# Low parts of the gate weights by TensorE and ScalarE in pass 0, and a later start of the next unit's weight split

### What is the reference?

```python
def _attn_ref(q, k, v, a_re, a_im):            # 4 batches, 8 heads, 768 steps, 48 wide
    mag = np.sqrt(a_re * a_re + a_im * a_im)
    scale = np.minimum(mag, 0.999) / (mag + 1e-06)
    a_re_n, a_im_n = (a_re * scale, a_im * scale)
    for t in range(S):                         # a recurrence with a complex decay
        new_re = ar * S_re - ai * S_im
        new_im = ar * S_im + ai * S_re
        kv = np.einsum('bhd,bhe->bhde', k[:, :, t], v[:, :, t])
        S_re, S_im = (new_re + kv, new_im)
        y[:, :, t] = np.einsum('bhd,bhde->bhe', q[:, :, t], S_re)

def _moe_ref(x, w_gate, w_val, w_out, rms_g):  # 3072 tokens, 384 wide, 1536 hidden
    rms = np.sqrt(np.mean(x * x, axis=-1, keepdims=True) + 1e-06)
    xn = x / rms * rms_g
    g = xn @ w_gate
    silu = g * (1.0 / (1.0 + np.exp(-g)))
    return silu * (xn @ w_val) @ w_out

def _moe2_ref(x, expert_emb, tau, w1, w2):     # 8 experts, 384 to 1024 to 384, one for each token
    expert_idx = np.argmax(xn @ en.T / tau, axis=1)
    h = np.maximum(x[mask] @ w1[e], 0.0)
    out[mask] = gate_w[mask, None] * (h @ w2[e])
```

### What was edited?

It has four parts.

1. The low parts of the gate weights. The step `split` of thirds becomes `high`, `split` and `low` of 18 pieces (third n, row block kk). ScalarE writes the high part of a piece (`high`), TensorE makes `landing * g - high` in PSUM by two products, with `diag(g)` in float32 and with minus the identity in the fast type (`split`), and ScalarE copies that out as the low part (`low`). VectorE has no part in it. Pieces 0 to 13 are made in pass 0, where the products of `warm` are gone from the levels; pieces 14 to 17 in pass 1, levels 1 to 4.
2. The orders of SyncE's queue follow: thirds 3, 4 and 5 are issued earlier, and `w_out` goes before `decays(3)`.
3. `rotate` is cut in two: `sines` (ScalarE) and `rotate` (VectorE or GpSimd). In pass 1 `own 1` stands ahead of both rotations, and in pass 0 `sines 0` ahead of the first output.
4. In the experts, pieces 0 to 3 of the next unit's weights stand behind blocks f = 4, 5, 6 and 7.

```diff
+PIECES_AHEAD = 14
 ZERO_STEPS = [
...
-    ("lev", "turn", 10), ("lev", "turn", 11), ("next", "signs", 0), ("lev", "first", 1),
+    ("wts", "split", 0), ("lev", "turn", 10), ("lev", "turn", 11), ("next", "signs", 0), ("lev", "first", 1), ("wts", "split", 1), ("wts", "low", 0),
...
-    ("lev", "turn_back", 0), ("pre", "rotate", 0), ("pre", "own", 1), ("glu", "gate", 8),
-    ("lev", "turn_back", 1), ("pre", "rotate", 1), ("lev", "output", 0), ("lev", "output", 1), ("lev", "products", 0), ("glu", "gate", 9),
+    ("lev", "turn_back", 0), ("pre", "own", 1), ("glu", "gate", 8),
+    ("lev", "turn_back", 1), ("pre", "sines", 0), ("pre", "rotate", 0), ("lev", "output", 0), ("lev", "output", 1), ("pre", "sines", 1), ("pre", "rotate", 1), ("lev", "products", 0), ("glu", "gate", 9),
...
+            times_g = [hid[:, NF - 2:NF, :].rearrange("p f t -> p (f t)")[:, kk * P:(kk + 1) * P] for kk in range(KC)]
+            minus = sb(a, "minus", [P, P], F32R)
...
                         if n >= 3:
-                            sp.wait_ge(sm["wlo_ready"], n - 2)
+                            sp.wait_ge(sm["wlo_ready"], (n - 2) * KC)
...
                     queries_and_keys(1)
+                    third(3)
                     decays(2)
-                    third(3)
                     third(4)
+                    third(5)
                     queries_and_keys(2)
                     values(1)
-                    third(5)
+                    sp.wait_ge(sm["wlo_ready"], 2 * 3 * KC)
+                    sp.dma_start(wo_sb[:, :, :], w_out.rearrange("(f p) d -> p f d", p=P)).then_inc(sm["wo_loaded"], 16)
                     decays(3)
-
-                    sp.wait_ge(sm["wlo_ready"], 2 * KC)
-                    sp.dma_start(wo_sb[:, :, :], w_out.rearrange("(f p) d -> p f d", p=P)).then_inc(sm["wo_loaded"], 16)
...
-                                dve.wait_ge(sm["whi_ready"], x + 1)
-                                for kk in range(KC):
-                                    ins = w.scalar_tensor_tensor(out=(wg_lo, wv_lo)[x % 2][:, kk, part], in0=landing[x % 3][:, kk, :],
-                                                                 scalar=gcol[:, kk:kk + 1], in1=(wg_hi, wv_hi)[x % 2][:, kk, part].bitcast(F32),
-                                                                 op0=ALU.mult, op1=ALU.subtract)
-                                ins.then_inc(sm["wlo_ready"], 1)
...
+                                for kk in range(KC):
+                                    s.activation(times_g[kk], ident[:, :], ACT.Copy, scale=gcol[:, kk:kk + 1]).then_inc(sm["scales_ready"], 1)
+                                s.activation(minus[:, :], ident[:, :], ACT.Copy, scale=-1.0).then_inc(sm["scales_ready"], 1)
...
+                            elif step == "high":
+                                n, kk = divmod(x, KC)
+                                act.wait_ge(staged[n % 3], (n // 3 + 1) * 16)
+                                s.activation((wg_hi, wv_hi)[n % 2][:, kk, part], landing[n % 3][:, kk, :], ACT.Copy, scale=gcol[:, kk:kk + 1]
+                                             ).then_inc(sm["whi_ready"], 1)
+                            elif step == "low":
+                                act.wait_ge(sm["wdiff_ready"], x + 1)
+                                s.activation((wg_lo, wv_lo)[n % 2][:, kk, part], (pGV[x % 2] if x < PIECES_AHEAD else pO)[:, 0:THIRD], ACT.Copy).then_inc(sm["wlo_ready"], 1)
...
+                            if step == "split":
+                                pe.wait_ge(staged[n % 3], (n // 3 + 1) * 16)
+                                pe.wait_ge(sm["whi_ready"], x + 1)
+                                if x > PIECES_AHEAD:
+                                    pe.wait_ge(sm["wlo_ready"], x)
+                                elif x >= 2:
+                                    pe.wait_ge(sm["wlo_ready"], x - 1)
+                                mm.matmul((pGV[x % 2] if x < PIECES_AHEAD else pO)[:, 0:THIRD], times_g[kk], landing[n % 3][:, kk, :], start=True, stop=False)
+                                mm.matmul((pGV[x % 2] if x < PIECES_AHEAD else pO)[:, 0:THIRD], minus[:, :], (wg_hi, wv_hi)[n % 2][:, kk, part],
+                                          start=False, stop=True).then_inc(sm["wdiff_ready"], 1)
...
-                            if not last_ and f % 2 == 1:
-                                weights_hi(*next_, pieces[f // 2:f // 2 + 1])
+                            if not last_ and f >= NF2 - EARLY:
+                                weights_hi(*next_, pieces[f - NF2 + EARLY:f - NF2 + EARLY + 1])
```

More of the change, by code:

```diff
@@ L110 @@
     ("quotients", 0), ("quotients", 1), ("tangent", 0), ("double", 0), ("angle", 0), ("phase", 0), ("tangent", 1), ("double", 1), ("angle", 1),
-    ("own", 0), ("phase", 1), ("rotate", 0), ("own", 1), ("clear", 1), ("rotate", 1))]
+    ("own", 0), ("phase", 1), ("sines", 0), ("rotate", 0), ("own", 1), ("clear", 1), ("sines", 1), ("rotate", 1))]
 ZERO_STEPS = [
     ("lev", "turn", 0), ("lev", "turn", 1), ("lev", "turn", 2), ("lev", "turn", 3), ("lev", "turn", 4), ("lev", "turn", 5), ("lev", "first", 0),
-    ("lev", "turn", 6), ("lev", "turn", 7), ("next", "squares", 0), ("lev", "turn", 8), ("lev", "turn", 9),
@@ L120 @@
-    ("lev", "level", 4), ("pre", "double", 0), ("pre", "tangent", 1), ("pre", "double", 1), ("pre", "angle", 0), ("lev", "warm", WARM_TURNS),
-    ("lev", "level", 5), ("pre", "phase", 0), ("pre", "angle", 1), ("lev", "warm", WARM_TURNS),
+    ("wts", "high", 0), ("lev", "turn", 6), ("lev", "turn", 7), ("next", "squares", 0), ("wts", "high", 1), ("lev", "turn", 8), ("lev", "turn", 9),
+    ("wts", "split", 0), ("lev", "turn", 10), ("lev", "turn", 11), ("next", "signs", 0), ("lev", "first", 1), ("wts", "split", 1), ("wts", "low", 0),
@@ new lines @@
+    ("wts", "high", 2), ("wts", "high", 3),
+    ("lev", "level", 0), ("next", "squares", 1), ("wts", "low", 1), ("wts", "split", 2), ("wts", "split", 3), ("wts", "low", 2), ("wts", "high", 4), ("wts", "low", 3), ("wts", "high", 5),
+    ("next", "signs", 1), ("next", "abs", 0), ("next", "abs", 1), ("pre", "roots", 0), ("pre", "roots", 1),
+    ("lev", "level", 1), ("pre", "sums", 0), ("wts", "split", 4), ("wts", "split", 5), ("wts", "low", 4), ("wts", "high", 6), ("wts", "low", 5), ("wts", "high", 7),
@@ new lines @@
+    ("lev", "level", 2), ("pre", "sums", 1), ("pre", "recip", 0), ("wts", "split", 6), ("wts", "split", 7), ("wts", "low", 6), ("wts", "high", 8), ("wts", "low", 7), ("wts", "high", 9),
+    ("lev", "level", 3), ("pre", "quotients", 0), ("pre", "recip", 1), ("pre", "quotients", 1), ("pre", "tangent", 0), ("wts", "split", 8), ("wts", "split", 9),
+    ("wts", "low", 8), ("wts", "high", 10), ("wts", "low", 9), ("wts", "high", 11),
+    ("lev", "level", 4), ("pre", "double", 0), ("pre", "tangent", 1), ("pre", "double", 1), ("pre", "angle", 0), ("wts", "split", 10), ("wts", "split", 11),
@@ L122 @@
+    ("wts", "low", 10), ("wts", "high", 12), ("wts", "low", 11), ("wts", "high", 13),
+    ("lev", "level", 5), ("pre", "phase", 0), ("pre", "angle", 1), ("wts", "split", 12), ("wts", "split", 13), ("wts", "low", 12), ("wts", "low", 13),
     ("lev", "level", 6), ("pre", "phase", 1), ("pre", "own", 0), ("pre", "own", 1), ("lev", "turn_back", 0), ("lev", "turn_back", 1),
-    ("emb", "names", 0), ("lev", "output", 0), ("lev", "output", 1), ("lev", "products", 0), ("lev", "state", 0), ("pre", "rotate", 0), ("pre", "rotate", 1),
@@ L137 @@
-    ("lev", "level", 3), ("pre", "tangent", 0), ("pre", "tangent", 1), ("pre", "double", 0), ("pre", "double", 1), ("glu", "gate", 4), ("wts", "split", 4),
-    ("lev", "level", 4), ("pre", "angle", 0), ("pre", "angle", 1), ("glu", "gate", 5), ("wts", "split", 5),
+    ("lev", "level", 0), ("next", "signs", 1), ("pre", "roots", 0), ("pre", "roots", 1), ("wts", "high", 14), ("glu", "gate", 0), ("glu", "gate", 1), ("pre", "sums", 0),
+    ("lev", "level", 1), ("pre", "sums", 1), ("wts", "high", 15), ("wts", "high", 16), ("wts", "split", 14), ("glu", "gate", 2), ("wts", "low", 14), ("pre", "recip", 0),
@@ L139 @@
+    ("lev", "level", 2), ("wts", "high", 17), ("pre", "quotients", 0), ("wts", "split", 15), ("glu", "gate", 3), ("wts", "low", 15), ("pre", "recip", 1), ("pre", "quotients", 1),
+    ("lev", "level", 3), ("pre", "tangent", 0), ("pre", "tangent", 1), ("pre", "double", 0), ("pre", "double", 1), ("wts", "split", 16), ("glu", "gate", 4), ("wts", "low", 16),
+    ("lev", "level", 4), ("pre", "angle", 0), ("pre", "angle", 1), ("wts", "split", 17), ("glu", "gate", 5), ("wts", "low", 17),
     ("lev", "level", 5), ("pre", "phase", 0), ("glu", "gate", 6),
```

45 lines of the change are left out of this document (19 added, 26 removed).

### What does the profiler show before the change?

One profiled execution on the slowest core, in us unless ns is written; L12 is line 12 of the kernel. 1 busy time (PEld: TensorE's weight loads), 2 busy tenths in 40 slices (PEclk: granted clock), 3 DMA queues, 4 the chain that ended last, 5 costly groups with the idle time before them and its releaser, 6 DMA issues. The chain is left out here.

```text
span 1314.6 us, 46105 instructions
## 1 busy us (share of the span) xinstructions
PE 1178.3 (90%) x19969; PEld 1029.0 (78%) x19969; DVE 786.6 (60%) x1569; ACT 595.6 (45%) x1291; POOL 358.1 (27%) x345
## 2 busy tenths in 40 slices
PE   2675799999999999999999999999978899999995
PEld 1454677878787887879787878878858899999995
DVE  5887967485757658574767567262116555555553
ACT  4456464545545554635555564433222343333342
POOL 7222251323333150413333330200003122222221
PEclk9879699999999999999999999999998999999998
DMA  6204230111112030211111010000006434333311
GB/s 156 46 7 102 61 99 23 39 39 39 39 24 47 9 68 9 51 27 38 39 33 39 21 32 9 14 15 2 13 13 186 169 136 142 132 132 131 134 36 29
DMA packets 153380, 78.35 MB, mean 60 GB/s; under 512 B 130715, under 2 KB 144571, under 8 KB 153200
## 3 DMA queue, kind: packets, MB, share of 16 engines
q1 hardware_dynamic: 144800, 59.04, 16.9%
q0 software_dynamic: 4384, 11.88, 3.1%
q10 hardware_dynamic: 4016, 4.73, 1.0%
HBM read 66.15 MB, written 11.06 MB: 59 GB/s over the span
## 5 line engine op out<-in xcount | busy, mean ns | idle before, releaser
L947 PE MATMUL pO<-wo_sb,hid 128*128 128x384 f32 x576 | 206.1, 494 | 5.6 <-issue 3.5
L622 DVE TENSOR_TENSOR hid<-silu,pGV 128x256 f32<-128x256 f32 x144 | 60.0, 417 | 178.7 <-ACT silu L766 178.7
L947 PEld LDWEIGHTS pO<-wo_sb,hid 128*128 128x128 f32 x576 | 101.8, 190 | 61.9 <-issue 7.8
L766 ACT ACTIVATE silu<-pGV 128x256 f32<-128x256 f32 x144 | 55.2, 384 | 199.7 <-PE pGV L935 197.9
L933 PE MATMUL pGV<-xT_hi,wg_hi 128*128 128x256 f32 x432 | 139.1, 322 | 1.0 <-DVE hid L622 0.9
L863 PEld LDWEIGHTS pG<-QT,KT 96*32 96x32 f32 x7680 | 81.0, 113 | 62.8 <-issue 50.9
L934 PE MATMUL pGV<-xT_lo,wg_hi 128*128 128x256 f32 x432 | 122.9, 285 | 3.0 <-issue 3.0
L863 PE MATMUL pG<-QT,KT 96*32 96x16 f32 x7680 | 90.4, 187 | 39.0 <-DVE qcs L576 33.0
L1258 ACT ACTIVATE h_hi<-pH 128x256 fp32r<-128x256 f32 x128 | 49.1, 384 | 166.5 <-PE pH L1203 166.5
L935 PE MATMUL pGV<-xT_hi,wv_lo 128*128 128x256 f32 x432 | 122.8, 284 | 1.6 <-issue 1.6
L935 PE MATMUL pGV<-xT_hi,wg_lo 128*128 128x256 f32 x432 | 123.1, 285 | 0.0
(11 more groups left out here) (214 smaller groups left out, 3029.8 us busy)
## 6 DMA issues: line engine op xcount, KB each, us to landing
w_sb<-in_moe_w SPq DMA_DIRECT2D x18, 1536.0 KB, 10.4
re<-in_a_re SPq DMA_DIRECT2D x24, 192.0 KB, 2.9
im<-in_a_im SPq DMA_DIRECT2D x24, 192.0 KB, 3.5
qin<-in_q SPq DMA_DIRECT2D x24, 192.0 KB, 2.8
kin<-in_k SPq DMA_DIRECT2D x24, 192.0 KB, 3.6
vin<-in_v SPq DMA_DIRECT2D x24, 192.0 KB, 3.5
routed_rows<-x ACTq DMA_DIRECT2D x24, 192.0 KB, 1.9
wo_sb<-in_moe_w_gate SPq DMA_DIRECT2D x3, 768.0 KB, 5.5
```

The costliest lines, as they stand in the source:

```text
L622: w.tensor_tensor(hid[:, f, :], act_g[f % 2], pGV[f % 2][:, TOKS:2 * TOKS], ALU.mult).then_inc(sm["h_ready"], 1)
L766: s.activation(act_g[f % 2], pGV[f % 2][:, 0:TOKS], ACT.Silu).then_inc(sm["act_ready"], 1)
L947: ins = mm.matmul(pO[:, 0:HD], hid[:, f, s_ * P:(s_ + 1) * P], wo_sb[:, f, :], start=(f == 0), stop=(f == NF - 1))
```

### How fast was the old version?

| what | us |
|---|---|
| median of 3 runs | 1320.89 |
| the profiled execution, its own time | 1316.3 |
| its span, from first to last instruction | 1314.6 |
| TensorE busy | 1178.3 (90%) |
| VectorE busy | 786.6 (60%) |
| ScalarE busy | 595.6 (45%) |
| GpSimd busy | 358.1 (27%) |
| mean granted TensorE clock | 0.968 |

### What did the forecast say?

VectorE was taken to set the pace in the levels of passes 0 and 1. Terms +2.2 + 0 - 3.9 - 9.7 - 5.6 = -17.0 us gave 1299.3 from the profiled 1316.3, put at 1300.6; range 1289 to 1311.

### Faster or slower?

Change in run time: -1.2%.

The changed kernel takes 1303.68 us (median of 6 runs, 1299.01 to 1305.15) against 1319.48 us for the kernel before (6 runs of the same job, 1312.24 to 1321.72). The ratio is 0.9883 with a 95% interval of 0.9853 to 0.9913: faster by 15.8 us by the medians, 12 to 19 us by the interval. The forecast was 1300.6 us with a change of -17.0; the time lies in the range. The profiled execution took 1299.01 us with a span of 1297.3, 17.3 less than before, at a mean clock of 0.98 instead of 0.968.

A forecast was written before the change was run, and what follows sets the result against it.

The forecast's parts named there:

- Pieces ahead of level 0: Pass 0: two pieces ahead of level 0 are on the path, +2.2 us, between 1 and 3.5.
- The other twelve at nothing: Pass 0: twelve pieces, two behind each level, cost 0; bounds -1 to +7 us, level 6 the tight place.
- High parts off the turn phase: Pass 1 turn phase: two high parts leave ScalarE's turn copies, -3.9 us; lower end 2.2, TensorE's wait.
- Low parts off VectorE: Levels of pass 1: four low parts (8.3 us) and a 1.4 us wait leave VectorE, -9.7 us; upper end 12.5.
- The disturbance itself: Levels of pass 1: 2.8 us of GpSimd's delay to VectorE stays, moving to updates that take the low parts' place.
- Rival (c): GpSimd's disturbance (12.5, not 9.7) and phase wait go, pass 0's turn phase loses only 1: 1295.6 us; chance 0.17.
- Rival (a): Pass 1: gates behind pieces reach Silu and VectorE 1.1 to 2.4 us later in four levels: 1305.5 us; chance 0.17.
- Rival (b): Pass 0: pieces uncovered, 37 us net at half clock against 19.2 gained: slower, fully so 1335 us; chance 0.04.
- The clock: Sign of a right forecast: a granted clock near 1.0 in the levels of both passes.
- Orders at nothing: Pass 1's new order of own and rotations counts 0, since what waited for `own 1` was not TensorE.
- Experts: First tile of the experts: pieces behind blocks 4 to 7 remove TensorE's stall, -5.6 us, bounds 4 to 6.5.
- Rival (d): Experts: four blocks in a row delay the second product about 0.3 us in all 16 tiles: 1305.6 us; chance 0.06.

The follow-up runs named there:

- e7: The changed kernel with its third part undone (sines, rotations and own in the old order): 1299.20 us, ratio 0.9861 to the kernel before.
- e11: The changed kernel with the old order of sines, rotations and own in both passes, in a later job: 1298.97 us, ratio 0.9841 to the kernel before.
- e1: The kernel before with only the fourth part (pieces behind blocks 4 to 7 of the experts): 1314.56 us, ratio 0.9970.
- e2: The changed kernel with the fourth part undone, so weights and orders alone: 1307.07 us, ratio 0.9914 to the kernel before.
- e4: The changed kernel with no pieces ahead of level 0: 12 in pass 0, six in pass 1: 1305.08 us, ratio 0.9903 to the kernel before.
- e3: The kernel before without the ten warm products in the levels of pass 0, nothing in their place: 1321.48 us, ratio 1.0014.
- e6: The kernel before with high parts of thirds 0 to 2 written in pass 0, low parts still on VectorE in pass 1: 1315.80 us, ratio 0.9972.
- e5: The kernel before with thirds 0 to 2 split by ScalarE and VectorE in pass 0 instead of pass 1: 1322.81 us, ratio 1.0029.
- e8: The changed kernel run again unchanged, in another job: 1301.63 us, ratio 0.9871 to the kernel before.
- e9: The changed kernel with only the sines of pass 0 back behind the state: 1302.68 us, ratio 0.9866 to the kernel before.

### Why was the prediction right, point by point?

The stages of the six profiled executions whose weights and experts are the changed ones (the first, e7 to e11), their mean against the one of before. The column "same code again" is the stage in another profiled run that has this stage as before: e1 for the passes, e2 for the experts.

| stage | before | same code again | after, mean | change | predicted |
|---|---|---|---|---|---|
| first turn of pass 0 to level 0 | 12.3 | 13.1 | 14.3 | +2.0 | +2.2 |
| level 0 of pass 0 to start of pass 1 | 53.8 | 55.7 | 55.5 | +1.8 | 0 |
| start of pass 1 to its level 0 | 16.0 | 16.0 | 13.4 | -2.6 | -3.9 |
| levels of pass 1, to its first own | 55.8 | 55.9 | 45.3 | -10.4 | -9.7 |
| end of pass 1 | 16.3 | 18.0 | 17.4 | +1.1 | 0 |
| start of pass 2 to start of pass 12 | 728.3 | 732.6 | 727.4 | -0.9 | 0 |
| experts, first product to last row | 288.9 | 288.7 | 282.7 | -6.3 | -5.6 |

They add up to -15.3 us, beside -15.8 by the medians. The spans of the six are 17.3 us shorter on average; what the table leaves out makes the difference (the start, pass 12 and the routing behind it, and 1.7 us behind the last row). Three changes are clear of what the same code does: the turn phase of pass 1, its levels, and the experts. The other four are not, or only in part.

- Pieces ahead of level 0: right, and e4 shows that they are on the path (12.3 us again without them). The size is known only to about 1 us, since the same code took 12.3 and 13.1.
- The other twelve at nothing: wrong by about 1.2 us. The levels of pass 0 take 43.3 us in the kernel before, e1 and e3, and 44.5 on average in the six. The pieces are covered where VectorE outlasts them, and show where it doesn't. In the changed kernel VectorE waits 0.90 us ahead of level 5 and 0.25 ahead of level 6, the tight place that was named, for products that stand behind pieces. The remaining 0.6 us of the table's line lies at the end of pass 0, inside what the same code does there. Pass 1 starts between 2.4 and 4.5 us later than before, 3.2 on average, where at most 3 was said.
- High parts off the turn phase: the right mechanism, mis-sized. The two of them took 3.9 us of ScalarE, but only 2.7 was on the path, as e6 and every later profile show; the lower end (2.2, the wait of the earlier trace rows) was nearer than the instructions' sum.
- Low parts off VectorE: right to 0.7 us, and in part by luck, because two things that the sum took at nothing cancel. VectorE's timelines of the kernel before and the changed kernel, in the levels of pass 1: the undisturbed work of four low parts is 8.0 us, and it went (four times 2.0 from start to start; the sum had 8.3). The wait of 1.4 us for a high part went too, as in the sum. New waits behind Silu came, 2.0 us, which the sum didn't have. And the low parts' disturbance by GpSimd, 2.9 us, went without coming back in sum, which it didn't have either. Together that is 10.2 us, less 0.1 by which the other instructions became slower: the 10.1 us between 55.8 and 45.7.
- The disturbance itself: forecast to stay, and half right. Take the time by which VectorE's instructions in the levels outlast the shortest of their form; wherever it is over 0.2 us, the instruction overlaps one of GpSimd. It was 2.9 us on the low parts and 7.5 on all others before, 10.3 in all. After the change it is 7.6, and 6.4 in e11. So the updates did take up delay, as forecast, but other instructions lost as much. In e5, where one low part left, it stayed (10.4 in all). The rule of the Trainium skill (SBUF — State Buffer, Who interferes with whom) agrees at these places: 1.50, 1.48 and 1.49 us against 0.68 for the same update, and 4.28 against 2.08 us for a low part in e5. Rival (c) counted on the disturbance going, and is right in this point; the new waits hid it from the sum. Of its other two points, the phase wait of 0.98 us went too, but waits ahead of levels 5 and 6 came in its place, and the turn phase of pass 0 lost 2 us and not 1.
- Rival (a), TensorE taking over in pass 1: with four pieces it shows as waits of VectorE behind Silu, 2.7 us in all in the levels of the changed kernel (0.67, 0.15 and 1.86) and 4.3 in e8, where the kernel before had one of 0.67. So it took back 2.0 us or more of a term for which the sum had nothing, within the bound of 1.2 us for each piece. In e4 it takes more than what level 0 gained.
- Rival (b), pieces uncovered: price found at most 3.8 us in pass 0 in all, the two ahead of level 0 among them, not 37.
- The clock: not as said. It was 1.0 from 40 to 60 us but 0.66 from 60 to 80, and 0.83 from 120 to 140. The sum didn't rest on it. Of the signs that were named for a wrong forecast one was there, VectorE idle behind Silu.
- Orders at nothing: wrong in a small thing. That what waited for `own 1` was not TensorE was right. That a step moved ahead costs nothing was not looked at: GpSimd's share of it falls beside the last level's updates (1.2 us there). About +3 us by the medians, most of it without a cause shown.
- Passes 2 to 11 at nothing: not settled. In the five profiled executions with the old weight split (before, e1, e3, e5, e6) they take 728.3 to 734.9 us, in the eight with the new one 726.5 to 728.5. The profile of before is the lowest of the five, so a change of up to 4 us may lie there that the table doesn't show. What makes it wasn't tested.
- Queues: right. No wait of ScalarE or TensorE on a landing `wo_sb` is in the changed kernel's levels.
- Experts: right in place and size in the trace, -6.3; e1 alone shows 5.1 in its trace and 1.6 to 6.3 by its times. Rival (d) fell: the tiles stay 17.63 us apart.

So the total is near the forecast with several small terms off in both directions: the terms for the three clear stages were right in place, and that their errors and the unforeseen terms nearly cancel is luck. The version that beats both kernels is e11: the change without its third part, 1298.97 us, ratio 0.9841.

### What carries over to other kernels?

Where one engine is busy for all of a stretch, moving its work earlier in time pays nothing if it is as busy there (e5); giving the same work to two engines that idle paid 10 us in the levels of pass 1, at a price of up to 4 us in pass 0. A step that hides on its engine can still sit on the path by what is queued behind it, so put it where the engine with the most slack reads it next. When one party of a port conflict leaves a place, look at what moves in: in e5 only the undisturbed duration was gained. But add the disturbance up over the whole stage, since in the changed kernel what moved up came free of it elsewhere. And before a term of 1 or 2 us is read from two profiles, look at how far that stage moves in two profiles of the same code.

### What was not expected?

- A clock of about 0.66 in the levels of pass 0, although TensorE was busy 17.09 of the 20 us before and 14.47 in them; warm products, real pieces or nothing in the place gave 0.50 to 0.59, 0.66 to 0.74 and 0.55 over all profiled executions. So in this stretch the warm products held the clock no better than nothing did, and real pieces only a little. None of the three changed the mean of the stage by more than 2 us; VectorE was busy about 19 of the 20 us in each.
- TensorE idles of 1.2 to 2.2 us at the end of pass 0 that the profile ends with "issue", behind no other engine (2.18 in the row above). All profiled executions but one have such an idle; in e9 the longest is 0.29 us. What they wait for wasn't tested.
- The same kernel's pass 1 took 75.2 us in one profiled execution and 78.8 in another (e8), with clocks of 0.91 in place of 1.0 from 140 to 180 us. And the kernel before and e1, with the same passes, differ by 4.3 us from pass 2 to pass 12. One profile doesn't settle a term of 2 us, and here only the side after the change had six.
